# One-hots of the token table laid out with the tile innermost, in two halves

**Profiler page.** The page is one execution under the profiler, slowest core; times in us unless marked ns, Lnnn a source line. Parts: engine busy times, 40 slices in busy tenths (PEclk is TensorE's granted clock), DMA queues, the critical chain, the costliest instruction groups (busy, mean ns, idle before and its releaser), DMA issues.

```text
span 1254.4 us, 22314 instructions
## 1 busy us (share of the span) xinstructions
PE 1211.0 (97%) x7266; PEld 1016.0 (81%) x7267; DVE 336.1 (27%) x514; ACT 350.1 (28%) x482; POOL 344.5 (27%) x344
## 2 busy tenths in 40 slices
PE   8995899999999999999999999989999999999998
PEld 7994678888888888888888888778888888888887
DVE  5777621111111111111111111134441413232120
ACT  3443033234342332433333324312121111111111
POOL 5449025134241340331523405232130201110000
PEclk8998699999999999999999999989999999999999
DMA  9995025223232241331423313232121111110001
GB/s 363 397 322 159 26 79 182 70 89 128 69 106 84 74 146 39 109 109 42 135 90 108 109 42 114 95 96 66 51 57 45 51 51 34 59 32 19 26 1 67
DMA packets 44483, 123.57 MB, mean 99 GB/s; under 512 B 5808, under 2 KB 5936, under 8 KB 44400
## 3 DMA queue, kind: packets, MB, share of 16 engines
q1 hardware_dynamic: 25056, 73.80, 17.6%
q0 software_dynamic: 8240, 27.01, 7.6%
q10 hardware_dynamic: 11136, 22.03, 4.6%
HBM read 96.34 MB, written 28.31 MB: 99 GB/s over the span
## 4 chain that ended last, share of the span: by engine, by line
PE 94%; DVE 2%; issue 1%; DMA 1%; ACT 1%; POOL 0%; SPq 0%; POOLq 0%; ACTq 0%; DVEq 0%
PE A_ps L1018 8%; PE A_ps L1020 8%; PE A_ps L1019 8%; PE H_ps L1018 8%; PE Y_ps L1018 8%; PE Y_ps L1020 8%; PE H_ps L1020 8%; PE H_ps L1019 8%; PE Y_ps L1019 8%; PE HT_ps L1049 4%; PE O_ps L961 2%; PE S_ps L937 2%; PE XG_ps L1027 2%; PE G_ps L976 1%; PE C_ps L1020 1%; PE X_ps L1020 1%
## 5 line engine op out<-in xcount | busy, mean ns | idle before, releaser
L388 POOL TENSOR_TENSOR wL<-raw,wH 128x1024 f32 (+1 forms) x72 | 171.8, 2404 | 248.8 <-ACT wH L561 247.3
L835 DVE TENSOR_TENSOR hTL<-HT_ps,hTH 128x1024 fp32r<-128x1024 f32 x55 | 67.3, 1224 | 566.1 <-ACT hTH L545 566.1
L1018 PE MATMUL A_ps<-x2TH,wH 128*128 128x512 f32 (+1 forms) x456 | 176.4, 387 | 1.4 <-DVE x2TL L861 1.4
L1020 PE MATMUL A_ps<-x2TH,wL 128*128 128x512 f32 (+1 forms) x456 | 174.3, 382 | 0.0
L1019 PE MATMUL A_ps<-x2TL,wH 128*128 128x512 f32 (+1 forms) x456 | 174.3, 382 | 0.0
L1018 PE MATMUL H_ps<-wH,xTH 128*128 x424 | 171.5, 404 | 1.3 <-issue 1.2
L1018 PE MATMUL Y_ps<-wH,hTH 128*128 x424 | 167.1, 394 | 2.6 <-DVE hTL L835 2.6
L1020 PE MATMUL Y_ps<-wH,hTL 128*128 x424 | 166.4, 392 | 0.0
L1020 PE MATMUL H_ps<-wH,xTL 128*128 x424 | 166.2, 392 | 0.0
L1019 PE MATMUL H_ps<-wL,xTH 128*128 x424 | 164.7, 389 | 0.0
L1019 PE MATMUL Y_ps<-wL,hTH 128*128 x424 | 164.5, 388 | 0.0
(11 more groups left out here) (185 smaller groups left out, 1465.2 us busy)
## 6 DMA issues: line engine op xcount, KB each, us to landing
raw<-weights SPq DMA_DIRECT2D x76, 512.0 KB, 3.7
y_rows<-ys ACTq DMA_DIRECT2D x53, 256.0 KB, 2.8
vS<-vW SPq DMA_DIRECT2D x24, 520.0 KB, 7.5
kS<-kW SPq DMA_DIRECT2D x24, 344.0 KB, 7.8
qs<-qT SPq DMA_DIRECT2D x24, 256.0 KB, 6.2
x_rows<-xa ACTq DMA_DIRECT2D x24, 256.0 KB, 5.8
out<-raw SPq DMA_DIRECT2D x24, 256.0 KB, 2.0
y_rows<-x_rows ACTq DMA_DIRECT2D x1, 1792.0 KB, 9.4
```

The lines of the kernel that those rows point to most:

```text
L388: pool.tensor_tensor(wL[:, bass.ds(at, CH)], raw[j][:], wH[:, bass.ds(at, CH)].bitcast(F32), ALU.subtract).then_inc(w_split, 1)
L835: dve.tensor_tensor(hTL[:], HT_ps[:], hTH[:].bitcast(F32), ALU.subtract).then_inc(hTL_ready, 1)
L1018: mm(out_, xH, wH_, start=first, stop=False)
L1020: return mm(out_, xL, wH_, start=False, stop=last)
```

**Old kernel.**

| | us |
|---|---|
| time, median of 3 | 1261.56 (1257.05, 1261.56, 1261.84) |
| the profiled execution's own time | 1256.16 |
| its span | 1254.4 |
| mean granted TensorE clock | 0.981 |
| TensorE matmul busy | 1211.0 (97%) |
| VectorE, ScalarE, GpSimd busy | 336.1, 350.1, 344.5 |

**Reference program.**

```python
def _moe_ref(x, w_gate, w_noise, noise, w1, w2):
    logits = x @ w_gate
    noisy_logits = logits + np.log1p(np.exp(x @ w_noise)) * noise
    top2 = np.argpartition(-noisy_logits, 2, axis=1)[:, :2]
    ...
    for e in range(E):
        for k in range(2):
            mask = top2[:, k] == e
            h = np.maximum(x[mask] @ w1[e], 0.0)
            out[mask] += top2_w[mask, k, None] * (h @ w2[e])
    return out
```

**Modification.** The column one-hot changes its layout from [tile, m] to [m, tile], and its scaled copies from [part, tile, m] to [m, part, tile], so that the 110 columns that one matmul moves lie side by side. Column one-hots, row one-hots and the copy scaled by u are written for the first 24 pairs and then for the other 24; the copy scaled by p moves from VectorE to ScalarE. TensorE waits for each half once. The comparison reads the plain number row, and the widened table for columns, written by GpSimd in 11 pieces during attention, is gone; 2640 bf16 elements of padding take its place in memory.

```diff
-        iota_tm = sb("iota_tm", [P, SPREADS * TS, TOPK * U], BF16, sc)
-        numbers = sb("numbers", [P, max(SPREADS * RS, SPREADS * TS)], BF16, sc)
+        sb("between", [P, 2640], BF16, sc)
+        numbers = sb("numbers", [P, SPREADS * RS], BF16, sc)
...
-        onehot_c = sb("onehot_c", [P, T, TOPK * U], BF16, sc)
-
-        onehot_t = sb("onehot_t", [P, 2, T, TOPK * U], BF16, sc)
+        onehot_c = sb("onehot_c", [P, TOPK * U, T], BF16, sc)
+
+        onehot_t = sb("onehot_t", [P, TOPK * U, 2, T], BF16, sc)
...
             for i in range(SPREADS):
                 for j in range(2):
                     spread(2 * i + 2 + j)
-                    wide, rows = ((iota_tm, TS), (iota_rm, RS))[j]
-                    pool.tensor_copy(wide[:, i * rows:(i + 1) * rows, :],
-                                     numbers[:, i * rows:(i + 1) * rows].unsqueeze(2).to_broadcast([P, rows, TOPK * U])
-                                     ).then_inc(wide_iotas, 1)
+                pool.tensor_copy(iota_rm[:, i * RS:(i + 1) * RS, :],
+                                 numbers[:, i * RS:(i + 1) * RS].unsqueeze(2).to_broadcast([P, RS, TOPK * U])
+                                 ).then_inc(wide_iotas, 1)
...
+            act.wait_ge(const_step, 11)
+            for h in range(2):
+                ms = slice(h * TOPK * U // 2, (h + 1) * TOPK * U // 2)
+                act.wait_ge(r_column, h + 1)
+                act.activation(onehot_t[:, ms, 1], onehot_c[:, ms], ACT.Copy, scale=token_p).then_inc(r_token, 1)
...
-            dve.wait_ge(wide_iotas, 2 * SPREADS)
-            step(tt(onehot_c[:], iota_tm[:, 0:T], col_b[:].unsqueeze(1).to_broadcast([P, T, KU]), ALU.is_equal))
-            tt(onehot_t[:, 0], onehot_c[:], tile_m[:].rearrange(cflat).unsqueeze(1).to_broadcast([P, T, KU]),
-               ALU.mult).then_inc(r_token, 1)
-            ts(onehot_t[:, 1], onehot_c[:], token_p, None, ALU.mult).then_inc(r_token, 1)
-            for q in range(QT):
-                m = slice(q * KU // QT, (q + 1) * KU // QT)
-                tt(onehot_r[:, :, m], iota_rm[:, 0:P, m], row_b[:, m].unsqueeze(1).to_broadcast([P, P, KU // QT]),
-                   ALU.is_equal).then_inc(r_onehot, 1)
+            dve.wait_ge(wide_iotas, SPREADS)
+            tile_of = tile_m[:].rearrange(cflat)
+            for h in range(2):
+                ms = slice(h * KU // 2, (h + 1) * KU // 2)
+                half = [P, KU // 2, T]
+                tt(onehot_c[:, ms], numbers[:, 0:T].unsqueeze(1).to_broadcast(half),
+                   col_b[:, ms].unsqueeze(2).to_broadcast(half), ALU.is_equal).then_inc(r_column, 1)
+                for q in range(h * QT // 2, (h + 1) * QT // 2):
+                    m = slice(q * KU // QT, (q + 1) * KU // QT)
+                    tt(onehot_r[:, :, m], iota_rm[:, 0:P, m], row_b[:, m].unsqueeze(1).to_broadcast([P, P, KU // QT]),
+                       ALU.is_equal).then_inc(r_onehot, 1)
+                dve.wait_ge(r_column, h + 1)
+                tt(onehot_t[:, ms, 0], onehot_c[:, ms], tile_of[:, ms].unsqueeze(2).to_broadcast(half),
+                   ALU.mult).then_inc(r_tile_of, 1)
...
-            pe.wait_ge(r_token, 2)
             for m in range(TOPK * U):
-                if m % (TOPK * U // QT) == 0:
-                    pe.wait_ge(r_onehot, m // (TOPK * U // QT) + 1)
-                last = mm(G_ps[:, 0:2 * T].rearrange("p (a t) -> p a t", a=2), onehot_r[:, :, m], onehot_t[:, :, :, m],
+                if m % (TOPK * U // 2) == 0:
+                    h = m // (TOPK * U // 2)
+                    pe.wait_ge(r_onehot, (h + 1) * QT // 2)
+                    pe.wait_ge(r_tile_of, h + 1)
+                    pe.wait_ge(r_token, h + 1)
+                last = mm(G_ps[:, 0:2 * T].rearrange("p (a t) -> p a t", a=2), onehot_r[:, :, m], onehot_t[:, m],
                           start=(m == 0), stop=(m == TOPK * U - 1))
```

More of the change, by code:

```diff
@@ L49 @@
 SPREADS = U // 2 - 1
-RS, TS = -(-P // SPREADS), -(-T // SPREADS)
+RS = -(-P // SPREADS)
 QT = 4
@@ L243, in build @@
         r_onehot = sem("r_onehot")
+        r_column = sem("r_column")
+        r_tile_of = sem("r_tile_of")
         r_token = sem("r_token")
```

**Effect.** New time over old: 0.9923, so faster.

| | before | after |
|---|---|---|
| time, median | 1260.49 us (1257.05 to 1261.84, 4 runs) | 1249.70 us (1247.17 to 1251.38, 4 runs) |
| profiled execution: time, span | 1256.16, 1254.4 | 1250.20, 1248.5 |
| instructions of VectorE, ScalarE, GpSimd | 514, 482, 344 | 515, 484, 333 |
| mean granted TensorE clock | 0.981 | 0.984 |

The ratio is 0.9923, with a 95% interval of 0.9906 to 0.9939: 9.7 us less (7.7 to 11.8). The two medians of the table are 10.8 us apart, inside that interval.

The account below looks back on a forecast made before the run. The prediction took the table stretch as bounding, with every engine waiting behind it: 4.5 us less there and 0 to 1 us for GpSimd's missing copies, likeliest 1256.5 us, range 1251 to 1261.

Parts of the forecast that it names:

- The stride, not the column count, sets the pace of before: Table matmuls on TensorE: the moving operand's stride of 48 elements, not its 110 columns, makes them start 0.27 us apart.
- The weights keep their stride, and their load of 161 ns becomes the bound: Table matmuls after the change: strided weight loads limit them to an estimated 0.165 us each, 4.0 us a half.
- The table's term: One-hots and table matmuls: the table ends at 147.8 against 152.3, 4.5 us less.
- GpSimd's eleven copies, priced at 0 to 1 us in attention: Attention: eleven copies of 0.39 us leave GpSimd, which mostly waits for TensorE there; gain 0 to 1 us.
- What the table gains reaches the end nearly whole: Table stretch: TensorE has nothing left ahead and every engine waits behind, so nearly all time gained there shortens the kernel.
- VectorE at half its rate with the broadcast innermost: Column one-hots on VectorE: half the rate of 0.58 ns an element, about 1.45 us per half of 1320.
- TensorE would then wait for the second half: Between the table's matmul halves: TensorE finishes the first in 4.0 us, then waits 0.8 us for VectorE.
- ScalarE's part hides: One-hot copy scaled by p, on ScalarE: about 1.3 us a half, hidden behind VectorE's row quarters.
- The 50 transposes and the gather behind the table shift unchanged: Behind the table's reading: this work moves earlier with the table and keeps its length.

**Why the prediction was too cautious.**

The prediction was 1256.5 us, in a range of 1251 to 1261: 4.5 us less for the token table and 0 to 1 us for GpSimd's missing copies. The kernel took 1249.7 us, 9.7 us less than before by the ratio.

The main cause of the 9.7 us is the stride of the matmuls' moving operand. With 48 bf16 elements between neighbouring columns, 48 matmuls of 110 columns started 0.27 us apart, at granted clocks of 1.00 and of 0.50 alike; with the columns side by side they start 0.091 us apart at 0.50, and 0.065 at 1.00. The new layout alone, without halves, without ScalarE's share and with GpSimd's copies kept, cut the stretch from the first one-hot to the table's reading from 18.28 to 12.31 us and the time by 5.4 us, to 1254.7. The second cause is 2.4 us less ahead of the last stage's first gather, by GpSimd's shorter program.

- **The stride, not the column count, sets the pace of before: right.** With halves and ScalarE's share alone, in the old layout, the matmuls kept 0.27 us each, and the time fell by 1.3 us, hardly beyond the noise. With the operand read and written in the strided layout again, 24 matmuls took 6.7 us instead of 2.2, and the kernel 1265.0 us.
- **The failed step: "The weights keep their stride, and their load of 161 ns becomes the bound", 0.165 us each, 4.0 us a half.** The second half took 2.1 us. The load's duration stayed at 167 ns while matmuls started every 0.091 us, so this duration is not the time for which a load holds TensorE; a pace is read from starts. The table's term was 4.5 us and measured 6.4. About 1.8 us of the miss are this, all from the second half, since the first waits for VectorE either way; VectorE's second half was also ready 0.2 us earlier than forecast. What would set the pace at the full clock, where the starts are 0.065 us apart, no run shows.
- **The second failed step: GpSimd's eleven copies, priced at 0 to 1 us in attention.** It was wrong in size and place. Putting the copies back cost 3.4 us beside the changed kernel on one chip. In attention at most one profile shows them: there it ended at 116.7 us, against 111.7 to 113.9 in the nine others, with the copies or without. From the last store of expert rows to the first gather of the last stage there were 5.83 to 6.10 us in all six profiles with eleven more GpSimd instructions, 3.51 to 3.53 in all four without. Eleven copies of a single column had the long gap, one copy of all 2640 elements the short one. That is 2.4 us which the sum did not have at all.
- **What the table gains reaches the end nearly whole: right.** The layout alone gained 6.0 us in the stretch and 5.4 in the time, halves and ScalarE's share alone 1.5 and 1.3.
- **VectorE at half its rate with the broadcast innermost: right.** 1.53 us a half of 1320 elements, where 1.45 were forecast. First and second half were ready 4.7 and 9.3 us behind the first one-hot, as 4.7 and 9.5 were forecast (the forecast's own terms add up to 4.7 us between the halves, not its 4.8). That TensorE would then wait for the second half was right too, 2.4 us instead of 0.8.
- **ScalarE's part hides: right.** 1.40 us a half, behind 1.8 us of row quarters. Halves and this move together were worth little beside the new layout: with the layout alone, and the p part on VectorE at 0.90 us, the stretch was 0.43 us longer.
- **"The 50 transposes and the gather behind the table shift unchanged": right within the spread.** The stretch from the table's reading to the first expert matmul was 10.5 us before and 10.0 after, and 10.0 to 10.6 in the profiles of kernels with the same router. The granted clock has a part in it. It was back at 1.00 0.3 us behind the reading of the table in the changed kernel's profile, where the 50 transposes that fill the wait took 5.9 us and TensorE was free before the gathered rows came, and 2.3 us behind it in the profile of before, where they took 6.9. But it is not all: with the eleven copies put back it was there 0.9 us behind the reading, and the stretch was 10.5 us, because TensorE waited 0.5 us for the rows.
- **What the gap holds.** The short and the long gap differ in packets of instructions: with the eleven instructions, three move between the store and the gather, without them one. I read it as GpSimd's code being loaded while it waits, at a boundary that the shorter program no longer crosses there. That eleven instructions more in GpSimd's program bring the longer gap is shown; that the packets are GpSimd's, and that it waits for them, is argued from their place and from the fact that only its program differed.
- The Trainium skill, "Runtime: NRT & Kernel Launch", section "Instruction fetch mechanics", says that an engine's code comes in blocks of 16 KiB, that a crossing is mostly hidden, and that a taken branch out of the loaded window stalls. The packets in the gap, 16 KB on queue 8 and 8 KB each on queue 14, and the loops that GpSimd leaves ahead of it would fit the last, but no run shows which engine they serve; if it is GpSimd, "mostly hidden" does not hold for the 2.3 us here. The Trainium skill, "SBUF — State Buffer", section "Specifications (TRN2)", says that memory has cachelines of 16 bytes and that each cross to a new line pays a penalty. The 96-byte stride agrees: 0.27 against 0.09 us a matmul.

Of the 9.7 us the traces place 8.8: 6.4 in the table and 2.4 in the gap. The rest is within the interval of 7.7 to 11.8, and attention and the expert tiles each move by more than it from one execution to the next. About 1 us more of the distance to the forecast is the median of before: the forecast started from 1261.56 us, and with a fourth run it was 1260.49.

**What to carry to other kernels.**

When many short matmuls start at the same distance at either granted clock, as the 0.27 us here, look at the stride of the moving operand before the number of columns, and read the pace from starts, not from the durations of loads. It can pay to let another engine write at half its rate to make that operand contiguous, as here, where scattered writes cost more than four times as much. When a kernel gains or loses a few instructions on an engine, compare the whole timeline of that engine, first of all behind loops and long waits: a fixed 2 us can appear or vanish far from the edit, and cover or imitate what it does.

**What the hardware showed that was not expected.**

- A moving operand with 96 bytes between columns: 0.27 us for 110 columns at both clock levels. The contiguous one: 0.091 us at the lower level, 0.065 at the higher.
- Weight loads of 161 to 167 ns, from a tile with the same stride, did not keep matmuls from starting every 0.065 to 0.091 us.
- Writes 96 bytes apart: VectorE 6.39 us and ScalarE 6.6 us for 1320 bf16 elements, overlapping, against 1.53 and 1.40 us into pieces of 55 elements.
- VectorE's two-tensor operation with one operand a broadcast innermost: 2.91 us for 2640 elements against 1.53; its tensor-scalar kept 0.90 us for 2640 in either layout.
- A gap of 3.5 or 5.9 us in GpSimd's stream, by eleven instructions of any size 700 us earlier in its program.
